# Shifting buffers in SBUF: the moving operands of the feed-forward matmuls stand 64 bytes off the weights modulo 128

## The chip, the core and the metric

The kernel runs on one core of one Trainium2 chip. Its time is the device time of one execution in microseconds (us), and lower is better. Before the change three runs gave a median of 1083.28 us (1083.07 to 1083.41). All work stands in one program with five instruction streams: TensorE (PE in the profile, its weight loads apart as PEld), VectorE (DVE), ScalarE (ACT), GpSimd (POOL) and SyncE (SP), which issues the DMAs.

## The reference

An attention layer with a compressive memory feeds two feed-forward layers:

```python
# attention: B, H, S, D = 4, 8, 576, 64
local   = softmax(causal(q @ k.T / sqrt(D))) @ v
mem_out = (phi(q) @ M_prev) / (phi(q) . z_prev + 1e-6)
x = g * mem_out + (1 - g) * local            # 2304 tokens x 512
# layer 1: d_model 512, d_ff 2048
h = x @ moe_w_in
g = where(h >= 1, h, where(h <= -1, 0, (h + 1) ** 2 / 4))
x = g @ moe_w_out
# layer 2
h = x @ moe2_w_in
g = max(h, 0) + alpha * min(h, 0)
out = g @ moe2_w_out                         # 2304 x 512, float32
```

## The kernel before

The first part, to about 335 us, is the attention: 16 pairs of heads, each with score matmuls, a softmax on DVE and ACT, transposes on TensorE and the products with v. In its loops each pair also loads a slice of the first layer's weights and splits it. The second part is the two feed-forward layers, and there TensorE does nearly all the work.

A feed-forward operand is held as two float32r numbers, a rounded one (`_hi`) and the rest (`_lo`), and a product is three matmuls: hi*hi, hi*lo and lo*hi. The 2304 tokens go in five blocks, four of 512 (`NB`) and a short one of 256. In a block the loop runs over 16 tiles `f` of the hidden dimension. For each tile `hidden` (L823 in the profile) runs 4 chunks x 3 matmuls. The stationary operand (the weights that LDWEIGHTS puts into the array) is a 128x128 piece of `w_hi` or `w_lo`, and the moving operand (which streams through) is a chunk of `x_hi` or `x_lo` of 512 columns. ACT, DVE and POOL make `g_hi` and `g_lo` from the result. Three tiles later `project` (L877) runs 4 x 3 matmuls on them. In layer 1 the weights `w_hi`, `w_lo` are stationary and `g` moves. In layer 2 it is the other way round: 128 columns of `g` are stationary and 512 columns of the weights move.

The weights of tiles 0 to 11 ("early") lie in `w_hi` and `w_lo`, those of tiles 12 to 15 ("late") in `w_hi_late` and `w_lo_late`. In the profile's names `y<-g_hi,w_lo_late` is a matmul whose moving operand is `g_hi` and whose stationary one is a piece of `w_lo_late`.

SBUF tensors are put one after another in the order in which `keep` (for the whole program) and `sb` (for one part) ask for them; each takes its size rounded up to 32 bytes per partition. So the byte address of each buffer follows from the list. Within the buffers of the feed-forward every tile, chunk and slot starts at a multiple of 512 bytes, so each operand keeps its buffer's address modulo 128:

| buffer | before: address, mod 128 | after: address, mod 128 |
|---|---|---|
| w_hi, w_lo | 53376, 102528: 0 | unchanged: 0 |
| x_hi, x_lo | 151680, 159872: 0 | 151744, 159936: 64 |
| g_hi, g_lo | 174304, 180448: 96 | 174400, 180544: 64 |
| w_hi_late, w_lo_late | 186592, 202976: 96 | 186752, 203136: 0 |
| attention operands of TensorE (q_in, k_in, phi, v_in, m_in, q_diag, kphiT, prob, prT, ident, ident16, hide16) | all 96 | all 64 |

Distance of the moving operand from the stationary one, modulo 128:

| matmuls | before | after |
|---|---|---|
| hidden, early tiles, both layers | 0 - 0 = 0 | 64 |
| hidden, late tiles, both layers | 0 - 96 = 32 | 64 |
| project, layer 1, early tiles | 96 - 0 = 96 | 64 |
| project, layer 1, late tiles | 96 - 96 = 0 | 64 |
| project, layer 2, early tiles | 0 - 96 = 32 | 0 - 64 = 64 |
| project, layer 2, late tiles | 96 - 96 = 0 | 0 - 64 = 64 |
| attention | 0 | 0 |

Of the kernel before, what the change touches and what calls it, by code (L numbers as in the profile page):

```python
# [14 lines left out]
F32 = mybir.dt.float32  # L15
# [6 lines left out]
P = 128  # L22
# [35 lines left out]
def after(eng, sem, count):  # L58

    if not isinstance(count, int) or count > 0:  # L60
        eng.wait_ge(sem, count)


def fused_kernel(nc, q, k, v, M_prev, z_prev, beta, w1_in, w1_out, w2_in, w2_out, alpha, out):
# [10 lines left out]
    with top:  # L75
        def sem(name):
            return top.enter_context(nc.semaphore(name))

        def keep(name, shape, dt):
            return top.enter_context(nc.sbuf_tensor(name, shape, dt))  # L80
# [2 lines left out]
        xT_flat = xT[:].rearrange("p c t -> p (c t)")  # L83
        w_hi = keep("w_hi", [P, EARLY, WT], F32R)
        w_lo = keep("w_lo", [P, EARLY, WT], F32R)
        x_hi = keep("x_hi", [P, KC, NB], F32R)
        x_lo = keep("x_lo", [P, KC, NB], F32R)
        half_col = keep("half_col", [P, 1], F32)
        alpha_in = keep("alpha_in", [P, FT], F32)

        w_raw_in = sem("w_raw_in")
# [4 lines left out]
        with ExitStack() as ctx:  # L96
            def sb(name, shape, dt=F32):
                return ctx.enter_context(nc.sbuf_tensor(name, shape, dt))
# [645 lines left out]
        with ExitStack() as ctx:  # L744
# [8 lines left out]
            g_raw = sb("g_raw", [P, 2, NB])  # L753
            g_hi = sb("g_hi", [P, G_RING, NB], F32R)
            g_lo = sb("g_lo", [P, G_RING, NB], F32R)
            w_hi_late = sb("w_hi_late", [P, FT - EARLY, WT], F32R)
            w_lo_late = sb("w_lo_late", [P, FT - EARLY, WT], F32R)
            w_stage = sb("w_stage", [P, 2, WT])
# [7 lines left out]
            s_half = sem("s_half")  # L766
# [8 lines left out]
            def weights(f):  # L775
                return (w_hi[:, f], w_lo[:, f]) if f < EARLY else (w_hi_late[:, f - EARLY], w_lo_late[:, f - EARLY])
# [6 lines left out]
            def size(b):  # L783

                return SHORT if isinstance(b, int) and b == BLOCKS - 1 else NB
# [14 lines left out]
            def rest_of_x(dve, layer, b, chunks=range(KC)):  # L800

                t = size(b)
                for c in chunks:
                    dve.wait_ge(s_xhi[layer], KC * b + c + 1)
                    dve.tensor_tensor(x_lo[:, c, 0:t], xT[:, c, bass.ds(NB * b, t)],
                                      x_hi[:, c, 0:t].bitcast(F32), ALU.subtract).then_inc(s_xlo[layer], 1)
# [43 lines left out]
            def blocks_of(eng, step):  # L850

                step(0, True, False)
                with eng.Fori(1, BLOCKS - 1) as b:
                    step(b, False, False)
                step(BLOCKS - 1, False, True)
# [102 lines left out]
                    blocks_of(pool, block_of(layer))  # L958

            def feed_vector(dve):  # L960
                dve.memset(half_col[:], 0.5).then_inc(s_half, 1)
                def fill(n):

                    layer, f = FILLS[n]
                    hi, lo = weights(f)
                    dve.wait_ge(s_stage[n % 2], 32 * (n // 2 + 1))
                    if layer == 1:
                        dve.wait_ge(s_out[0], FT * (BLOCKS - 1) + f + 1)
                    dve.tensor_copy(hi, w_stage[:, n % 2, :]).then_inc(s_wfill_hi, 1)
                    dve.wait_ge(s_wfill_hi, n + 1)  # L970
                    dve.tensor_tensor(lo, w_stage[:, n % 2, :], hi.bitcast(F32), ALU.subtract)\
                       .then_inc(s_wfill, 1)

                def activate(layer, b, f):
                    n = FT * b + f
                    t = size(b)
                    h = hid[:, f % RING, 0:t]
                    dve.wait_ge(s_h[layer], n + 1)
                    after(dve, s_g[layer], n)
                    if layer == 0:  # L980

                        dve.tensor_scalar(part[:, 0:t], h, -1.0, 1.0, ALU.max, ALU.min).then_inc(s_part[0], 1)  # L982
                        dve.wait_ge(s_square[0], n + 1)
                        after(dve, s_glo[0], n - 1)
                        dve.tensor_tensor(g_raw[:, f % 2, 0:t], h, part[:, 0:t], ALU.max).then_inc(s_g[0], 1)  # L985
                    else:

                        dve.tensor_scalar(part[:, 0:t], h, 0.0, alpha_in[:, f:f + 1], ALU.min, ALU.mult)\  # L988
                           .then_inc(s_part[1], 1)
                        dve.wait_ge(s_part[1], n + 1)  # L990
                        after(dve, s_glo[1], n - 1)
                        dve.scalar_tensor_tensor(g_raw[:, f % 2, 0:t], h, 0.0, part[:, 0:t],
                                                 ALU.max, ALU.add).then_inc(s_g[1], 1)

                def block_of(layer):
                    def step(b, first, last):
                        if not first:
                            rest_of_x(dve, layer, b)
                        for f in range(FT):
                            activate(layer, b, f)  # L1000
                            if layer == 0 and first and 4 <= f < 4 + LATE:
                                fill(f - 4)
                            if layer == 0 and last and f >= 3 and f % 2 == 1:
                                fill(LATE + f // 2 - 1)
                            if layer == 1 and first and 1 <= f <= FT - SOON:
                                fill(LATE + SOON + f - 1)
                        if layer == 0 and last:
                            rest_of_x(dve, 1, 0)
                    return step

                blocks_of(dve, block_of(0))
                dve.wait_ge(s_alpha, 16)
                dve.wait_ge(s_glo[0], FT * BLOCKS)
                blocks_of(dve, block_of(1))

        with nc.Block() as block:

            @block.sync
            def _(sp):
                attend_sync(sp)  # L1020
                feed_sync(sp)

            @block.gpsimd
            def _(pool):
                attend_gpsimd(pool)
                feed_gpsimd(pool)

            @block.scalar
            def _(act):
                attend_scalar(act)  # L1030
                feed_scalar(act)

            @block.vector
            def _(dve):
                attend_vector(dve)
                feed_vector(dve)

            @block.tensor
            def _(pe):
                attend_tensor(pe)  # L1040
                feed_tensor(pe)
# [20 lines left out]
```

## Time and profile before

| | |
|---|---|
| median of 3 runs | 1083.28 us (1083.07 to 1083.41) |
| profiled execution: span from the first to the last instruction | 1081.8 us |
| what lies around the span (1083.28 less 1081.8) | 1.5 us |
| PE busy | 1063.8 us, 98%, 5434 matmuls |
| PEld, DVE, ACT, POOL busy | 76%, 47%, 35%, 27% |
| granted TensorE clock | 1.00 over the whole span |
| first feed-forward matmul | at 272.8 us |

The profile gives one execution. Its own device time is not listed beside the span, so the median stands for it. A matmul's duration overlaps with the next one's, since matmuls are pipelined: one of 512 columns is listed with about 0.39 us, while the next starts some 0.23 us later. What counts for the time is the distance from one start to the next, called the step in this document.

### The profile page before, as it was taken

How to read it: one execution, taken by the hardware profiler on the slowest of the kernel's cores; microseconds unless marked ns; L12 is line 12 of the kernel's file. 1: busy time of each engine (PE TensorE's matmuls, PEld its weight loads, DVE VectorE, ACT ScalarE, POOL GpSimd, SP SyncE). 2: the span in 40 equal slices, each digit the busy share in tenths (PEclk: the TensorE clock that was granted, in tenths of full speed). 3: DMA queues.
4: the chain of work that ended last, by engine and by line, in shares of the span. 5: the costliest groups of instructions: out<-in, count | busy, mean ns of one | idle time of the engine just before them, and what ended most of it. 6: DMA issues, size and time to landing. Idle time of an engine off the chain costs nothing.

```text
span 1081.8 us, 16242 instructions
## 1 busy us (share of the span) xinstructions
PE 1063.8 (98%) x5434; PEld 824.8 (76%) x5434; DVE 504.5 (47%) x977; ACT 376.3 (35%) x820; POOL 295.9 (27%) x230
## 2 busy tenths in 40 slices
PE   8999999999999999999999999999999999999998
PEld 5655565555788888888888899888888888888897
DVE  7788888887442322332332256752322322232232
ACT  5776676677422422332232233111211211211121
POOL 4243434431222222132222222322222122122222
PEclk9999999999999999999999999999999999999999
DMA  4333333331120000000000002310100100010010
GB/s 92 70 100 88 91 98 90 80 94 17 39 79 1 1 1 1 0 0 0 0 0 0 0 22 96 98 59 0 39 1 1 39 0 0 0 39 0 0 40 20
DMA packets 88613, 37.75 MB, mean 35 GB/s; under 512 B 63744, under 2 KB 82176, under 8 KB 88576
## 3 DMA queue, kind: packets, MB, share of 16 engines
q1 hardware_dynamic: 88576, 37.25, 12.6%
q8 instruction: 23, 0.38, 0.1%
q14 instruction: 14, 0.11, 0.0%
HBM read 32.52 MB, written 4.72 MB: 34 GB/s over the span
## 4 chain that ended last, share of the span: by engine, by line
PE 90%; DVE 4%; ACT 3%; issue 2%; SPq 0%; DMA 0%; ACTq 0%; DVEq 0%; POOL 0%
PE y L877 37%; PE hid L823 37%; PE score L626 5%; PE turn L639 4%; PE acc L658 3%; ACT prob L312 2%; DVE total_eps L480 2%; PE acc L648 1%; PE score L586 1%; DVE prob L491 1%; PE turn L586 1%; ACT prT L323 1%; PE turn L604 0%; DMA z_in<-in_z_prev 0%; DVE total_inv L485 0%
## 5 line engine op out<-in xcount | busy, mean ns | idle before, releaser
L952 POOL TENSOR_TENSOR g_lo<-g_raw,g_hi 128x512 fp32r<-128x512 f32 (+1 forms) x160 | 193.0, 1206 | 625.7 <-ACT g_hi L935 625.7
L935 ACT ACTIVATE g_hi<-g_raw 128x512 fp32r<-128x512 f32 (+1 forms) x160 | 94.3, 589 | 400.5 <-PE y L877 352.0
L823 PE MATMUL hid<-x_hi,w_hi 128*128 128x512 f32 (+1 forms) x480 | 177.6, 370 | 0.0
L823 PE MATMUL hid<-x_lo,w_hi 128*128 128x512 f32 (+1 forms) x480 | 177.5, 370 | 0.0
L823 PE MATMUL hid<-x_hi,w_lo 128*128 128x512 f32 (+1 forms) x480 | 176.7, 368 | 0.0
L988 DVE TENSOR_SCALAR part<-hid,alpha_in 128x512 f32<-128x512 f32 (+1 forms) x80 | 55.8, 697 | 246.7 <-PE hid L823 246.7
L982 DVE TENSOR_SCALAR part<-hid 128x512 f32<-128x512 f32 (+1 forms) x80 | 51.0, 637 | 191.0 <-PE hid L823 190.3
L929 ACT ACTIVATE part<-part,half_col 128x512 f32<-128x512 f32 (+1 forms) x80 | 54.5, 682 | 161.2 <-DVE part L982 160.9
L823 PEld LDWEIGHTS hid<-x_hi,w_hi 128*128 128x128 f32 x480 | 90.4, 188 | 17.0 <-ACT prob L312 0.2
L823 PEld LDWEIGHTS hid<-x_lo,w_hi 128*128 128x128 f32 x480 | 90.4, 188 | 15.9
L823 PEld LDWEIGHTS hid<-x_hi,w_lo 128*128 128x128 f32 x480 | 90.5, 189 | 15.8
L626 PE MATMUL score<-kphiT,q_diag 128*128 128x64 f32 (+7 forms) x320 | 100.5, 421 | 0.0
L312 ACT ACTIVATE prob<-score,low 128x64 f32<-128x64 f32 (+2 forms) x144 | 76.2, 531 | 58.2 <-DVE low L469 58.0
L877 PE MATMUL y<-g_hi,w_lo 128*128 128x512 f32 (+1 forms) x240 | 89.7, 374 | 0.0
L877 PE MATMUL y<-g_lo,w_hi 128*128 128x512 f32 (+1 forms) x240 | 89.7, 374 | 0.0
L877 PE MATMUL y<-g_hi,w_hi 128*128 128x512 f32 (+1 forms) x240 | 89.4, 373 | 0.0
L877 PE MATMUL y<-w_hi,g_hi 128*128 128x512 f32 x216 | 85.7, 397 | 0.0
L877 PE MATMUL y<-w_lo,g_hi 128*128 128x512 f32 x216 | 85.5, 396 | 0.0
L877 PE MATMUL y<-w_hi,g_lo 128*128 128x512 f32 x216 | 85.5, 396 | 0.0
L985 DVE TENSOR_TENSOR g_raw<-hid,part 128x512 f32<-128x512 f32 (+1 forms) x80 | 51.0, 638 | 66.2 <-ACT part L929 66.2
L491 DVE TENSOR_SCALAR prob<-prob,total_inv,rest 128x64 f32<-128x64 f32 (+2 forms) x144 | 77.1, 583 | 4.0 <-DVE total_inv L485 1.3
L469 DVE TENSOR_REDUCE low<-score 128x1 f32<-128x64 f32 (+2 forms) x144 | 67.4, 485 | 23.6 <-PE score L630 22.7
(100 smaller groups left out, 1698.7 us busy)
## 6 DMA issues: line engine op xcount, KB each, us to landing
w_stage<-in_moe_w_in SPq DMA_DIRECT2D x20, 256.0 KB, 2.7
w_stage<-in_moe_w_out SPq DMA_DIRECT2D x20, 256.0 KB, 3.0
q_in<-in_q SPq DMA_DIRECT2D x32, 128.0 KB, 2.5
k_in<-in_k SPq DMA_DIRECT2D x32, 128.0 KB, 2.4
v_in<-in_v SPq DMA_DIRECT2D x32, 128.0 KB, 2.4
out<-w_stage SPq DMA_DIRECT2D x4, 1024.0 KB, 4.2
w_raw<-in_moe_w_in SPq DMA_DIRECT2D x12, 256.0 KB, 2.7
w_raw<-in_moe_w_out SPq DMA_DIRECT2D x12, 256.0 KB, 2.9
```

Source lines behind the costliest of these rows:

```text
L312: act.activation(prob[:, PROB_AT[i]:PROB_AT[i] + n], score[:, at:at + n], ACT.Exp, bias=low[:, i:i + 1], scale=-1.0, accum_out=total[:, i: ...
L469: dve.tensor_reduce(low[:, i:i + 1], score[:, at:at + D * (i + 1)], AX.X, ALU.min).then_inc(s_low, 1)
L491: dve.tensor_scalar(tile, tile, total_inv[:, i:i + 1], rest2[:, bass.ds(hp, 1)], ALU.mult, ALU.mult).then_inc(s_scaled, 1)
L626: pe.matmul(score[:, at + lo:at + hi], q_diag[:, i, :], kT[:, lo:hi], start=True, stop=hi < n)
L823: mm = pe.matmul(hid[:, f % RING, 0:size(b)], wgt[:, at], x[:, c, 0:size(b)], start=c == 0 and wgt is hi and x is x_hi, stop=c == KC - 1 a ...
L877: mm = pe.matmul(dst, left, right, start=f == 0 and k == 0, stop=f == FT - 1 and k == 2)
L929: act.activation(part[:, 0:t], part[:, 0:t], ACT.Square, bias=half_col[:, 0:1], scale=0.5).then_inc(s_square[0], 1)
L935: act.activation(g_hi[:, f % G_RING, 0:t], g_raw[:, f % 2, 0:t], ACT.Copy)\
L952: pool.tensor_tensor(g_lo[:, f % G_RING, 0:t], g_raw[:, f % 2, 0:t], g_hi[:, f % G_RING, 0:t].bitcast(F32), ALU.subtract)\
L982: dve.tensor_scalar(part[:, 0:t], h, -1.0, 1.0, ALU.max, ALU.min).then_inc(s_part[0], 1)
L985: dve.tensor_tensor(g_raw[:, f % 2, 0:t], h, part[:, 0:t], ALU.max).then_inc(s_g[0], 1)
L988: dve.tensor_scalar(part[:, 0:t], h, 0.0, alpha_in[:, f:f + 1], ALU.min, ALU.mult)\
```

## The change

Two paddings of 64 bytes are put in, and `half_col` takes 64 bytes in place of 4 (32 with rounding). Its column 0 is still the only one written and read. The instructions of all five engines are the same in kind, shape, order and waits as before, so no order is shown; only addresses differ, as in the tables above.

```diff
         w_hi = keep("w_hi", [P, EARLY, WT], F32R)
         w_lo = keep("w_lo", [P, EARLY, WT], F32R)
+        keep("x_pad", [P, 16], F32)
         x_hi = keep("x_hi", [P, KC, NB], F32R)
         x_lo = keep("x_lo", [P, KC, NB], F32R)
-        half_col = keep("half_col", [P, 1], F32)
+        half_col = keep("half_col", [P, 16], F32)
         alpha_in = keep("alpha_in", [P, FT], F32)
...
             g_raw = sb("g_raw", [P, 2, NB])
             g_hi = sb("g_hi", [P, G_RING, NB], F32R)
             g_lo = sb("g_lo", [P, G_RING, NB], F32R)
+            sb("late_pad", [P, 16])
             w_hi_late = sb("w_hi_late", [P, FT - EARLY, WT], F32R)
             w_lo_late = sb("w_lo_late", [P, FT - EARLY, WT], F32R)
             w_stage = sb("w_stage", [P, 2, WT])
...
             def feed_vector(dve):
-                dve.memset(half_col[:], 0.5).then_inc(s_half, 1)
+                dve.memset(half_col[:, 0:1], 0.5).then_inc(s_half, 1)
```

## Rows read from the trace of the kernel before

**Rows 1.** The page: PE's busy time, and the granted clock in 40 slices.
```profile
PE 1063.8 (98%) x5434; PEld 824.8 (76%) x5434; DVE 504.5 (47%) x977; ACT 376.3 (35%) x820; POOL 295.9 (27%) x230
PEclk9999999999999999999999999999999999999999
```
**Rows 2.** The page: the chain that ended last, by engine, by line.
```profile
PE 90%; DVE 4%; ACT 3%; issue 2%; SPq 0%; DMA 0%; ACTq 0%; DVEq 0%; POOL 0%
PE y L877 37%; PE hid L823 37%; PE score L626 5%; PE turn L639 4%; PE acc L658 3%; ACT prob L312 2%; DVE total_eps L480 2%; PE acc L648 1%; PE score L586 1%; DVE prob L491 1%; PE turn L586 1%; ACT prT L323 1%; PE turn L604 0%; DMA z_in<-in_z_prev 0%; DVE total_inv L485 0%
```
**Rows 3.** Waits: who waited for whom, us in total, times, longest.
```profile
DVE part L988 <- PE hid L823: 246.7, 78, 6.5
```
**Rows 4.** Timeline of PE, layer 2, project, late tiles: start us, duration us, what.
```profile
844.49 0.39 PE L877 MATMUL y<-w_hi_late,g_hi 128*128 128x512 f32 x1
...
855.14 0.40 PE L877 MATMUL y<-w_lo_late,g_hi 128*128 128x512 f32 x1
```
**Rows 5.** Timeline of PE, layer 2, hidden, early tile 3: its 12 matmuls.
```profile
774.96 0.39 PE L823 MATMUL hid<-x_hi,w_hi 128*128 128x512 f32 x1
...
777.45 0.39 PE L823 MATMUL hid<-x_hi,w_lo 128*128 128x512 f32 x1
```
**Rows 6.** Timeline of PE, layer 2, project, early tile 11: 12 matmuls.
```profile
838.87 0.40 PE L877 MATMUL y<-w_hi,g_hi 128*128 128x512 f32 x1
...
841.45 0.40 PE L877 MATMUL y<-w_lo,g_hi 128*128 128x512 f32 x1
```
**Rows 7.** Groups of PE by form: count | busy us, mean ns. Distances 32, 96.
```profile
L877 PE MATMUL y<-w_hi,g_hi 128*128 128x512 f32 x216 | 85.7, 397 | 0.0
L877 PE MATMUL y<-w_lo,g_hi 128*128 128x512 f32 x216 | 85.5, 396 | 0.0
L877 PE MATMUL y<-w_hi,g_lo 128*128 128x512 f32 x216 | 85.5, 396 | 0.0
L877 PE MATMUL y<-g_hi,w_lo 128*128 128x512 f32 x192 | 76.2, 397 | 0.0
L877 PE MATMUL y<-g_lo,w_hi 128*128 128x512 f32 x192 | 76.1, 397 | 0.0
L877 PE MATMUL y<-g_hi,w_hi 128*128 128x512 f32 x192 | 76.0, 396 | 0.0
L823 PE MATMUL hid<-x_hi,w_lo_late 128*128 128x512 f32 x128 | 50.8, 397 | 0.0
L823 PE MATMUL hid<-x_hi,w_hi_late 128*128 128x512 f32 x128 | 50.7, 396 | 0.0
L823 PE MATMUL hid<-x_lo,w_hi_late 128*128 128x512 f32 x128 | 50.6, 395 | 0.0
```
**Rows 8.** The same view, distance 0 (one row of three for each late project).
```profile
L823 PE MATMUL hid<-x_hi,w_hi 128*128 128x512 f32 x384 | 150.5, 392 | 0.0
L823 PE MATMUL hid<-x_lo,w_hi 128*128 128x512 f32 x384 | 150.3, 391 | 0.0
L823 PE MATMUL hid<-x_hi,w_lo 128*128 128x512 f32 x384 | 149.6, 389 | 0.0
L877 PE MATMUL y<-w_hi_late,g_lo 128*128 128x512 f32 x72 | 28.0, 389 | 0.0
L877 PE MATMUL y<-g_hi,w_hi_late 128*128 128x512 f32 x64 | 24.9, 389 | 0.0
```
**Rows 9.** Timeline of PE, layer 2, short block, hidden: 12 matmuls of 256 columns.
```profile
1056.76 0.28 PE L823 MATMUL hid<-x_hi,w_hi 128*128 128x256 f32 x1
...
1058.08 0.28 PE L823 MATMUL hid<-x_hi,w_lo 128*128 128x256 f32 x1
```
**Rows 10.** The by-form view: 256 columns, distances 0 and 32.
```profile
L823 PE MATMUL hid<-x_hi,w_hi 128*128 128x256 f32 x96 | 27.1, 282 | 0.0
L823 PE MATMUL hid<-x_hi,w_lo_late 128*128 128x256 f32 x32 | 9.0, 280 | 0.0
```
**Rows 11.** Timeline of PEld: the weight load issued during the matmul at 844.49.
```profile
844.49 0.19 PEld L877 LDWEIGHTS y<-w_hi_late,g_lo 128*128 128x128 f32 x1
```

## The prediction

> **What bounds the kernel now.** I read the page first. TensorE is busy for 98% of the span at the full granted clock [rows 1], and the chain that ended last runs 90% over PE, 74% over the two feed-forward lines alone [rows 2]. Then the waits: the longest ones that concern the feed-forward are those of the other engines for PE, and DVE alone waited 246.7 us for one layer's hidden tiles [rows 3]. So in the feed-forward nothing delays TensorE. Its time there is the number of matmuls times the step from one start to the next. There are 3744: 3168 of 512 columns and 576 of 256.
>
> Next, the step, in the timeline. Where the late weights of layer 2 move past g, which stands at the same address modulo 128, 47 steps take 855.14 - 844.49 = 10.65 us: 226.6 ns each [rows 4]. Early hidden tiles, also at distance 0: 2.49 us for 11 steps, 226.4 ns [rows 5]. But the early weights of layer 2, 96 bytes from g, take 2.58 us for 11 steps, 234.5 ns [rows 6]. Engine, shape, type, clock and number of weight loads are the same in both. The durations in the groups by form tell the same for the whole trace. At distance 32 or 96 the groups have means of 395 to 397 ns [rows 7]; at distance 0 they have 389, with two at 391 and 392 [rows 8]. A duration is modelled, but it is the step plus the same 163 ns in both kinds (389 less 226.6, and 397 less 234.5), so differences of durations may be used as differences of steps.
>
> **The change part by part.** The instructions and waits are the same; only addresses move. In the attention all operands of TensorE go from 96 to 64 together, so every distance there stays 0: cost 0. If its matmuls felt the absolute address, the bound would be the spread in rows 7 of 8 ns on each, 5434 - 3744 = 1690 of them, 13.5 us either way; in rows 5 and rows 4 operands at 0 and operands at 96 have the same step, so I take 0. The wider `half_col` adds no work: column 0 alone is written and read. Copies and DMAs of the buffers move by 64 to 160 bytes. DVE, ACT and POOL have spans of idle time before each tile [rows 3], which hide some tens of ns on an operation; were that cover gone, DVE's wait is what would shrink, and PE would wait only after its 246.7 us are used up. If PE gets faster they are called sooner, by about 0.1 us in 5.6 us for a pair of tiles, far from using it up.
>
> What is left is the step in the feed-forward, where all distances become 64. No row of before has distance 64. First what can be removed: the excess of the present mix over 389 ns, group by group.
> - Layer 2, project, early [rows 7]: 216 x (8 + 7 + 7) ns = 4.75 us.
> - Layer 1, project, early [rows 7]: 192 x (8 + 8 + 7) ns = 4.42 us.
> - Hidden, late [rows 7]: 128 x (8 + 7 + 6) ns = 2.69 us.
> - Hidden, early [rows 8]: 384 x (3 + 2 + 0) ns = 1.92 us. These are themselves at distance 0; the excess is in tiles that follow a project at distance 96 or 32, as the undisturbed ones have the 226.4 ns of rows 5. If the disturbance goes, this goes too.
> - Late projects [rows 8]: under 0.1 us each, together 0.1 us.
> - Blocks of 256 columns: at distance 0 they step 1.32 us in 11, 120 ns [rows 9], and their durations are 282 and 280 ns at distance 0 and 32 [rows 10]. Nothing to gain.
>
> Sum: 13.9 us, if distance 64 steps as distance 0 does.
>
> Does it? The settled step is 226.6 ns for 512 columns and 120 for 256. The difference, 106.6 ns, is 256 columns at the upper clock level of 2.4 GHz, so on top of the columns (213.3 and 106.7 ns) there are 13.3 ns for each matmul, whichever the width. That is the time in which 32 columns pass, and 32 columns of four bytes are 128 bytes of a partition. Distances 32 and 96 cost the same within 1 ns, and they are the same modulo 64. A pattern that repeats every 64 bytes fits all that the rows show (0: 226.6; 32 and 96: 234) and makes 64 equal to 0. One that repeats only every 128 bytes and is symmetric also fits, and then 64 is free: better than 0, or the worst of all.
>
> Bounds for it: from below 213.3 and 106.7 ns, the columns alone, which makes 13.3 ns x 3744 = 49.9 us less than the sum's result. From above 240 ns, the longest step that rows 6 and their neighbours have at 10 ns resolution, 13.4 x 3168 = 42.4 us more. I take the value of rows 4 and 5, 226.6 ns, since of the two patterns it is the one that has a row with its number.
>
> Forecast: 1081.8 - 13.9 = 1067.9 us for the span, 1.5 us around it, so 1069.4 us, 1.3% below the median of 1083.3.
>
> Here a rule speaks against the change. The rows show that a weight load is issued at the moment at which its predecessor's matmul starts and is listed for 0.19 us [rows 4, 11], so both read SBUF together, and that the relation of their addresses is worth 8 ns [rows 6, 4]. The Trainium skill (TensorE: Matmul & The Clock Gate, Step-by-step: what each phase is for) says that TensorE has two independent SBUF read ports, and that loading the next tile's weights takes no read bandwidth from the running matmul. By that rule alone an offset would be worth nothing and the time would stay at 1083.3; the trace disagrees in its 8 ns, and the rule's case is the third rival below.
>
> **The rivals.**
>
> 1. *Any distance but 0 costs.* The weight load and the stream go smoothly only when they start on the same phase, and 64 disturbs as 32 and 96 do. For it: three groups at two distances cost alike [rows 7], and only distance 0 is quick [rows 8]. Against it: the step at 32 would hardly equal that at 96 to 1 ns if the disturbance didn't repeat. Place: all 3168 matmuls of 512 columns. Price: the average excess of rows 7 is (4.75 + 4.42 + 2.69) us / 1608 = 7.4 ns; 3168 x 7.4 ns = 23.4 us over the quick case, 1069.4 + 23.4 = 1092.8 us, slower by 9.5. It decides from a mean step of 226.6 + 13.9 us / 3168 = 231.0 ns on; above that the kernel is slower than before.
>
> 2. *Distance 64 keeps both reads apart.* At distance 0 the 13.3 ns may be collisions that only come regularly, and half of 128 bytes away some or all vanish. For it: 13.3 ns is more than nothing, and is the same for both widths [rows 4, 9], as befits a weight load of fixed length. Against it: no distance so far goes below the quick step. Taking half of the 13.3 ns, 6.7: 3744 x 6.7 ns = 25.1 us less, 1044.3 us. All of it would give the lower bound, 1019.5.
>
> By the Trainium skill (TensorE: Matmul & The Clock Gate, Back-to-back issue gap) warm matmuls follow each other in N/2.4 + 2.5 ns, an estimate of 215.8 ns for 512 columns. The rows have none so short; were it reached here the time would be near 1069.4 - 3744 x 10.8 ns = 1029 us.
>
> 3. *The change doesn't do what it says.* The 8 ns hang on something else that goes with these groups, such as which buffers are read or where the results go, and not on addresses modulo 128. Then the step stays as it is: 1083.3 us. For it: the slower groups are particular buffers. Against it: in layer 2 the same matmul on the same g is slow with early weights and quick with late ones, and in the hidden tiles it is the other way round, late slow and early quick [rows 7, 8]. It is the relation that goes with the step, not the buffer.
>
> **How the numbers follow.** Forecast (64 acts as 0): 0.45. Rival 1: 0.25. Rival 2: 0.20. Rival 3: 0.10. The forecast's own range is 1067 to 1072. For 8 times in 10 the range must reach to rival 1, with a few us beyond its 1092.8, and down to half of rival 2: 1044 to 1095. That leaves out half of rival 2 (0.10) and the dearer part of rival 1 (0.08). A change of 0.2% (2.2 us) is about the least that a measurement of this kernel tells from none. Faster by more: the forecast and rival 2, 0.65. Within: most of rival 3, 0.08. Slower by more: rival 1 and the rest, 0.27.
>
> **What the profile after would show.** If I am right, every 512-column group of both feed-forward lines has a mean of 389 ns, 12 steps make 2.72 us in hidden and in project, early and late, and the groups of 256 columns stay at 280 to 283. The span from the first feed-forward matmul to the last then shrinks by 13.9 us, and that first matmul still starts at 272.8 us. Rival 1 shows 396 ns everywhere, the late projects of rows 4 too. Rival 2 shows fewer than 389, and fewer than 282 in rows 10's groups. Rival 3 shows the same two levels in the same groups. A first matmul that starts later or earlier by more than 1 us, or attention groups with other means, would show that the absolute address counts, which I cost at nothing. The prediction is wrong if the mean step at distance 64 isn't within 1 ns of 226.6.

## The result, and the profile after

The changed kernel takes 1079.13 us (1078.96 to 1079.32, 5 runs) against 1083.29 us for the kernel before on the same chip: 4.2 us or 0.4% less, ratio 0.996 with a 95% interval of 0.9949 to 0.9971. The forecast was 1069.4 us. The sign was right and the size was not: the gain is 30% of the 13.9 us.

The page after, its busy times and the granted clock (these answer to rows 1), and the chain that ended last (rows 2):

```profile
PE 1059.0 (98%) x5434; PEld 822.0 (76%) x5434; DVE 504.1 (47%) x977; ACT 376.0 (35%) x820; POOL 296.9 (28%) x230
PEclk9999999999999999999999999999999999999999
...
PE y L879 37%; PE hid L825 37%; PE score L627 5%; PE turn L640 4%; PE acc L659 3%; ACT prob L313 2%; DVE total_eps L481 2%; PE acc L649 1%; PE score L587 1%; DVE prob L492 1%; PE turn L587 1%; ACT prT L324 1%; PE turn L605 0%; DMA z_in<-in_z_prev 0%; DVE total_inv L486 0%
```

TensorE is 4.8 us less busy, the other engines' busy times moved by at most 1.0 us, and the chain is the same (L825 and L879 are the former L823 and L877). The span is 1077.3 us, 4.5 less. From the first feed-forward matmul to the last it is 800.6 us against 804.8, and 0.3 us went from the attention ahead of it.

The groups of PE by form, after: count | busy us, mean ns of one. First those of [rows 7], then those of [rows 8], then the 256-column ones of [rows 10]:

```profile
L879 PE MATMUL y<-w_hi,g_lo 128*128 128x512 f32 x216 | 84.9, 393 | 0.0
L879 PE MATMUL y<-w_hi,g_hi 128*128 128x512 f32 x216 | 84.6, 392 | 0.0
L879 PE MATMUL y<-w_lo,g_hi 128*128 128x512 f32 x216 | 84.4, 391 | 0.0
L879 PE MATMUL y<-g_hi,w_lo 128*128 128x512 f32 x192 | 75.9, 396 | 0.0
...
L825 PE MATMUL hid<-x_hi,w_lo_late 128*128 128x512 f32 x128 | 50.3, 393 | 0.0
...
L825 PE MATMUL hid<-x_hi,w_lo 128*128 128x512 f32 x384 | 151.0, 393 | 0.0
L825 PE MATMUL hid<-x_hi,w_hi 128*128 128x512 f32 x384 | 150.7, 393 | 0.0
L825 PE MATMUL hid<-x_lo,w_hi 128*128 128x512 f32 x384 | 150.1, 391 | 0.0
...
L879 PE MATMUL y<-w_hi_late,g_lo 128*128 128x512 f32 x72 | 28.3, 393 | 0.0
L879 PE MATMUL y<-w_lo_late,g_hi 128*128 128x512 f32 x72 | 28.0, 389 | 0.0
L879 PE MATMUL y<-g_hi,w_hi_late 128*128 128x512 f32 x64 | 25.3, 395 | 0.0
...
L825 PE MATMUL hid<-x_hi,w_hi 128*128 128x256 f32 x96 | 26.8, 279 | 0.0
L879 PE MATMUL y<-g_hi,w_lo 128*128 128x256 f32 x48 | 13.3, 276 | 0.0
```

Of the eighteen groups of 512 columns only one has the 389 ns that I forecast for all, `y<-w_lo_late,g_hi`; the other two matmuls of the same products have 392 and 393. The groups with long steps came down (397 to 392 in project of layer 2), but those with short steps went up: the late projects from 389 to 391 on average in layer 2 and to 395 in layer 1, hidden early from 390.7 to 392.3 on average. The timeline of PE after shows it by starts, over the same 48 late projects of layer 2 as [rows 4], and of layer 1:

```profile
841.13 0.39 PE L879 MATMUL y<-w_hi_late,g_hi 128*128 128x512 f32 x1
...
851.90 0.39 PE L879 MATMUL y<-w_lo_late,g_hi 128*128 128x512 f32 x1
...
442.68 0.39 PE L879 MATMUL y<-g_hi,w_hi_late 128*128 128x512 f32 x1
...
453.64 0.39 PE L879 MATMUL y<-g_hi,w_lo_late 128*128 128x512 f32 x1
```

10.77 us in 47 steps is 229.1 ns in layer 2 (226.6 before), and 10.96 us, 233.2 ns, in layer 1. So one distance modulo 128 has at least two steps. The steps of the whole trace, from start to start, group by group ("excess" is over 226.67 ns for 512 columns and 120.0 for 256):

| matmuls | before, ns | after, ns | excess before, us | excess after, us |
|---|---|---|---|---|
| hidden early, 512 | 229.2, 227.6 (layers 1, 2) | 229.2, 230.0 | 2.0 | 3.4 |
| hidden late, 512 | 233.6, 234.2 | 229.2, 230.4 | 2.8 | 1.2 |
| project layer 1 early, late | 234.3, 226.9 | 232.4, 233.1 | 4.5 | 4.6 |
| project layer 2 early, late | 234.0, 226.9 | 229.7, 229.1 | 4.8 | 2.5 |
| 256 columns: hidden; project of layer 1 | 119.3; 120.0 | 117.8; 113.7 | -0.3 | -2.0 |
| sum | | | 13.7 | 9.6 |

4.1 us, the measured gain. I had not forecast the last row: 1.8 of the 4.1 us come from the 576 matmuls of 256 columns.

### The profile page after: what moved, and what is told of

Read it like the earlier page. It is cut to its first block, busy times and chain, and to the rows that moved or that the text cites. A ratio compares the mean times of both kernels' runs of the same rounds, so it can differ in the third digit from the quotient of the medians.

```text
span 1077.3 us, 16242 instructions
## 1 busy us (share of the span) xinstructions
PE 1059.0 (98%) x5434; PEld 822.0 (76%) x5434; DVE 504.1 (47%) x977; ACT 376.0 (35%) x820; POOL 296.9 (28%) x230
## 4 chain that ended last, share of the span: by engine, by line
PE 90%; DVE 4%; ACT 3%; issue 2%; SPq 0%; DMA 0%; ACTq 0%; DVEq 0%; POOL 0%
PE y L879 37%; PE hid L825 37%; PE score L627 5%; PE turn L640 4%; PE acc L659 3%; ACT prob L313 2%; DVE total_eps L481 2%; PE acc L649 1%; PE score L587 1%; DVE prob L492 1%; PE turn L587 1%; ACT prT L324 1%; PE turn L605 0%; DMA z_in<-in_z_prev 0%; DVE total_inv L486 0%
## 5 line engine op out<-in xcount | busy, mean ns | idle before, releaser
L825 PE MATMUL hid<-x_hi,w_lo 128*128 128x512 f32 (+1 forms) x480 | 177.8, 370 | 0.0
L825 PE MATMUL hid<-x_hi,w_hi 128*128 128x512 f32 (+1 forms) x480 | 177.6, 370 | 0.0
L825 PE MATMUL hid<-x_lo,w_hi 128*128 128x512 f32 (+1 forms) x480 | 176.9, 369 | 0.0
L825 PEld LDWEIGHTS hid<-x_lo,w_hi 128*128 128x128 f32 x480 | 90.1, 188 | 16.7
L825 PEld LDWEIGHTS hid<-x_hi,w_hi 128*128 128x128 f32 x480 | 90.2, 188 | 16.6 <-ACT prob L313 0.2
L825 PEld LDWEIGHTS hid<-x_hi,w_lo 128*128 128x128 f32 x480 | 90.1, 188 | 16.0
L879 PE MATMUL y<-g_hi,w_lo 128*128 128x512 f32 (+1 forms) x240 | 89.2, 372 | 0.0
L879 PE MATMUL y<-g_lo,w_hi 128*128 128x512 f32 (+1 forms) x240 | 89.0, 371 | 0.0
L879 PE MATMUL y<-g_hi,w_hi 128*128 128x512 f32 (+1 forms) x240 | 88.9, 371 | 0.0
L879 PE MATMUL y<-w_hi,g_lo 128*128 128x512 f32 x216 | 84.9, 393 | 0.0
L879 PE MATMUL y<-w_hi,g_hi 128*128 128x512 f32 x216 | 84.6, 392 | 0.0
L879 PE MATMUL y<-w_lo,g_hi 128*128 128x512 f32 x216 | 84.4, 391 | 0.0
```

Of the source, the lines that this page charges most:

```text
L825: mm = pe.matmul(hid[:, f % RING, 0:size(b)], wgt[:, at], x[:, c, 0:size(b)], start=c == 0 and wgt is hi and x is x_hi, stop=c == KC - 1 a ...
L879: mm = pe.matmul(dst, left, right, start=f == 0 and k == 0, stop=f == FT - 1 and k == 2)
```

## The experiments

Eleven kernels tell the theories apart. All compute the same with the same instructions in the same order on every engine; only addresses differ. Theory A, the first one after the result, gives each distance modulo 128 a step of its own. Theory C, which came after the first four runs, takes the distance modulo 256 or more.

**All distances 0 modulo 128, at two absolute places.**

```diff
-        half_col = keep("half_col", [P, 1], F32)
+        half_col = keep("half_col", [P, 16], F32)    # e1_dist0: this alone
...
+        keep("w_pad", [P, 16], F32)                  # e2_dist0_at64: this too
         w_hi = keep("w_hi", [P, EARLY, WT], F32R)
```

> Before, with half_col widened to 64 bytes and no other padding: x, g and the late weights all stand at 0 modulo 128, as the early weights do, so every distance is 0. Theory A (each distance modulo 128 has a step of its own: 226.7 ns at 0, 234 at 32 and 96, 230.6 at 64 for 512 columns): every group of 512 columns has the mean duration of 389 ns and the 256-column ones 282; 13.7 us less than before, 1069.5 us, and 9.6 us less than the changed kernel. Theory B (the slow groups are slow by the buffers they read or by what runs around them, and the gain of the change was a by-product of moving everything): about 1079 to 1083 us, with groups at 392 to 397 ns left.

> As e1_dist0, with 64 bytes more ahead of w_hi, so that all operands of TensorE stand at 64 modulo 128 and every distance is still 0. Theory A (only the distance counts): the same as e1_dist0 within 1 us, 1069.5 us. Rival (the absolute place modulo 128 counts, 64 is the dear one): every 512-column group above 389 ns, up to the 230.6 ns step of the changed kernel, 1079 us or more.

Measured: 1080.80 us (1080.72 to 1081.22) and 1080.88 us (1080.71 to 1081.12), the kernel before at 1083.12: ratio 0.9978 (0.9969 to 0.9987) for both. Theory A asked for 1069.5, 11 us less, so it falls. Theory B's 1079 to 1083 fits, and stays open until the run that decides. Timeline of PE of e1_dist0, layer 1: project of an early tile, then the late ones of tiles 13 to 15.

```profile
392.56 0.40 PE L877 MATMUL y<-g_hi,w_hi 128*128 128x512 f32 x1
...
395.12 0.39 PE L877 MATMUL y<-g_hi,w_lo 128*128 128x512 f32 x1
...
445.29 0.39 PE L877 MATMUL y<-g_hi,w_hi_late 128*128 128x512 f32 x1
...
453.23 0.40 PE L877 MATMUL y<-g_hi,w_lo_late 128*128 128x512 f32 x1
```

232.7 ns (2.56 us, 11 steps) against 226.9 (7.94 us, 35 steps), both at distance 0 modulo 128. The first has 120960 bytes between g_hi and w_hi, which is 128 modulo 256; the second has 12288, which is 0. Hidden late is at 128 too and steps 232.4 to 233.0. That is theory C: the period is 256, or more. The two kernels' steps agree group by group within 0.1 ns, with all operands 64 bytes further on in e2_dist0_at64, so the absolute place counts for nothing.

**Other distances modulo 128.** x and g begin 8 or 4 numbers into buffers that are 128 bytes larger, so that they stand 32 or 16 bytes off the weights modulo 128.

```diff
-        x_hi = keep("x_hi", [P, KC, NB], F32R)
+        x_hi = shifted(keep("x_hi", [P, 32 + KC * NB], F32R), KC, X_OFF)   # x_lo, g_hi, g_lo likewise
...
+def shifted(flat, parts, off):
+    return flat[:, off:off + parts * NB].rearrange("p (c n) -> p c n", c=parts)
```

> All weights at 0 modulo 128, x and g at 32 by an offset of 8 numbers inside a buffer that is 128 bytes larger. Distance 32 in hidden and in project of layer 1, 96 in project of layer 2. Theory A: the 3168 matmuls of 512 columns step 234 ns, 7.4 ns over the step at distance 0: 23.4 us over e1_dist0, 1092.9 us. Rival (a distance is only dear where neighbours have another, in the changes between hidden and project): near e1_dist0 plus the changes, under 1075 us.

> As e3_dist32 with an offset of 4 numbers: distance 16 (112 in project of layer 2). No row so far has it. If the step grows evenly from 0 to 32: 230.3 ns, about 11.5 us over e1_dist0, 1081 us. If any distance but 0 is as dear as 32: 1092.9 us. If what counts is a place in units of 32 bytes or more, so that 16 is still the same unit: 1069.5 us.

Measured: 1087.62 us (1087.52 to 1087.84), ratio 1.0041 (1.0027 to 1.0054), and 1082.16 us (1082.06 to 1082.63), ratio 0.9991 (0.9982 to 1.0). Neither fits a level for each distance modulo 128: e3_dist32 steps between 231.0 and 233.8 ns where 234 was asked for. Modulo 256 the two kernels are mixtures. The 128 bytes in each buffer put `x_lo` and `g_lo` 128 bytes off `x_hi` and `g_hi`, so of the three matmuls of every product two stand at one distance and one at another: 32 with 160 and 96 with 224 in e3_dist32, 16 with 144 and 112 with 240 in e4_dist16. Their means are levels of no single distance. They don't contradict theory C, and that is all they show.

**All distances 0, and all 256, modulo 512.** The run that decides.

```diff
+            sb("g_pad", [P, 96])                     # e5_dist0_of_512: with half_col at 64 bytes, this alone
             g_hi = sb("g_hi", [P, G_RING, NB], F32R)
...
+        keep("x_pad", [P, 64], F32)                  # e6_dist256: and these two
         x_hi = keep("x_hi", [P, KC, NB], F32R)
...
+            sb("late_pad", [P, 64])
             w_hi_late = sb("w_hi_late", [P, FT - EARLY, WT], F32R)
```

> e1_dist0 with 384 bytes of padding ahead of g_hi, so that the moving and the stationary operand are a multiple of 512 bytes apart everywhere. In e1_dist0 the groups that stayed slow (hidden late, project early, steps of 232 to 233 ns) have distance 128 or 384 modulo 512, and those at 226.7 ns have 0. Theory C (the step depends on the distance modulo 256 or 512, and 0 is the quick one): every 512-column group at 389 ns, 11.4 us less than e1_dist0, 1069.4 us. Rival D (the slow groups of e1_dist0 were slow by which buffers or which turn of work they belong to, and 0 modulo 128 is all that the addresses do): 1080.8 us again.

> Every distance is 256 modulo 512. If the pattern repeats every 256 bytes, as e5_dist0_of_512: 1069.4 us under theory C. If it repeats every 512 bytes, 256 is a level of its own, and the steps of 3168 matmuls at up to 234 ns would make it up to 23 us longer, 1092. Under rival D: 1080.8 us.

Measured: 1069.93 us (1069.66 to 1070.15), ratio 0.9877 (0.9860 to 0.9893), and 1069.69 us (1069.67 to 1070.06), ratio 0.9875 (0.9859 to 0.9892), before at 1083.19. Theory C holds and rival D falls; 256 is as good as 0 modulo 512, so for the quick distance at least the pattern repeats every 256 bytes. The groups by form of e5_dist0_of_512, and its early project of the same tile as above by the timeline:

```profile
L824 PE MATMUL hid<-x_hi,w_hi 128*128 128x512 f32 x384 | 149.7, 390 | 0.0
...
L878 PE MATMUL y<-w_hi,g_hi 128*128 128x512 f32 x216 | 84.2, 390 | 0.0
...
L878 PE MATMUL y<-g_hi,w_lo 128*128 128x512 f32 x192 | 74.7, 389 | 0.0
L824 PE MATMUL hid<-x_hi,w_hi_late 128*128 128x512 f32 x128 | 49.8, 389 | 0.0
...
390.69 0.39 PE L878 MATMUL y<-g_hi,w_hi 128*128 128x512 f32 x1
...
393.18 0.39 PE L878 MATMUL y<-g_hi,w_lo 128*128 128x512 f32 x1
```

389 or 390 ns in every group of 512 columns, 226.4 ns a step (2.49 us, 11 steps). This is the profile that I had forecast for the changed kernel, and the time is the forecast one (1069.4) within 0.6 us. The sum over the groups was right for a kernel whose distances are all 0 modulo 256; the changed kernel is not that one.

**All sixteen distances in one trace.** The weight tile f is shifted by 16 f bytes.

```diff
-        w_hi = keep("w_hi", [P, EARLY, WT], F32R)
+        w_hi = keep("w_hi", [P, EARLY * (WT + STEP) + 16], F32R)           # STEP = 4 numbers
...
-                return (w_hi[:, f], w_lo[:, f]) if f < EARLY else ...
+                if f < EARLY:
+                    return tuple(w[:, f * (WT + STEP):f * (WT + STEP) + WT] for w in (w_hi, w_lo))
```

> The weight tile f is shifted by 16 f bytes, x and g stand at 64 modulo 256 and tile 0 at 128, so that hidden and project of layer 1 have distances 192, 176, ... 0, 240, 224, 208 modulo 256 for f = 0 to 15, and project of layer 2 their negatives. One trace shows the step of all 16 distances. Theory C with period 256: f = 12 (distance 0) steps 226.7 ns once settled, all others more, between 229 and 235; with the levels seen so far (231.1 at 16, 233.3 at 32, 229.6 at 64, 234 at 96, 232.7 at 128 and 192) a mean near 232, 17 us of excess, 1086 us. Rival: a distance not tried yet lies under 226.7 ns, and then it is the place for the operands.

Measured: 1085.80 us (1085.63 to 1086.06), ratio 1.0021 (1.0011 to 1.0031), the expected 1086. Timeline of PE, layer 1, hidden: tile 10 (distance 32), tile 11 (distance 16), tile 12 (distance 0), where of tile 12 the fifth matmul and the last stand after its first:

```profile
413.17 0.40 PE L828 MATMUL hid<-x_hi,w_hi 128*128 128x512 f32 x1
...
415.74 0.39 PE L828 MATMUL hid<-x_hi,w_lo 128*128 128x512 f32 x1
...
418.72 0.39 PE L828 MATMUL hid<-x_hi,w_hi 128*128 128x512 f32 x1
...
421.23 0.40 PE L828 MATMUL hid<-x_hi,w_lo 128*128 128x512 f32 x1
...
424.22 0.40 PE L828 MATMUL hid<-x_hi,w_hi_late 128*128 128x512 f32 x1
...
425.15 0.39 PE L828 MATMUL hid<-x_lo,w_hi_late 128*128 128x512 f32 x1
...
426.74 0.39 PE L828 MATMUL hid<-x_hi,w_lo_late 128*128 128x512 f32 x1
```

2.57 us in 11 steps (233.6 ns), 2.51 us in 11 (228.2), and in tile 12 four steps of 232.5 ns (0.93 us) and then seven of 227.1 (1.59 us): the step needs a few matmuls to settle after a tile at another distance. The last six steps of each tile in blocks 2 to 4, in ns (18 steps each; the sixth runs to the first matmul of the next tile, which stands at another distance):

| distance modulo 256 | 0 | 16 | 32 | 48 | 64 | 80 | 96 | 112 |
|---|---|---|---|---|---|---|---|---|
| hidden, layer 1 | 227.2 | 228.7 | 232.9 | 231.7 | 229.3 | 230.0 | 233.0 | 232.6 |
| project, layer 1 | 226.7 | 228.1 | 234.4 | 231.8 | 228.7 | 229.2 | 232.8 | 233.3 |
| project, layer 2 | 226.7 | 231.3 | 233.2 | 232.5 | 230.0 | 230.7 | 233.3 | 230.0 |

| distance modulo 256 | 128 | 144 | 160 | 176 | 192 | 208 | 224 | 240 |
|---|---|---|---|---|---|---|---|---|
| hidden, layer 1 | 231.3 | 233.1 | 234.4 | 232.3 | 232.6 | 233.2 | 232.9 | 232.7 |
| project, layer 1 | 230.8 | 232.3 | 233.8 | 231.8 | 232.5 | 232.8 | 232.9 | 228.1 |
| project, layer 2 | 233.8 | 233.5 | 234.3 | 230.7 | 233.3 | 234.9 | 232.9 | 238.5 |

No distance goes under 226.7 ns, and 0 is the quick one in all three. The levels also tell why the changed kernel is where it is: modulo 256 its hidden tiles and project of layer 2 stand at 64 (229 to 230 ns), its project of layer 1 at 192 (232.5), and its groups step 229.1 to 230.4 and 232.4 to 233.1. Near 0 the table is not clean: the same distance 240 has 228.1 in project of layer 1 and 238.5 in project of layer 2, where the roles of g and the weights are exchanged.

**The first part of the change alone.**

```diff
+        keep("x_pad", [P, 16], F32)
         x_hi = keep("x_hi", [P, KC, NB], F32R)
...
         alpha_in = keep("alpha_in", [P, FT], F32)
+        keep("x_tail", [P, 48], F32)
```

> The first part of the change alone: x_pad, and 192 bytes after alpha_in that put g and the late weights back to the place modulo 256 that they had before. Modulo 256 only the distances of hidden change: early tiles 0 to 64, late tiles 160 to 224. Theory C, with the steps settled in e10_scan16 (64: 229.3 to 230.0, 224: 233 ns; 256 columns: 117.8 and 118): hidden early 1152 x (230.0 - 228.4) = +1.8 us, hidden late about -0.4, the 288 early matmuls of 256 columns x (117.8 - 119.7) = -0.5; sum +0.9, 1084.1 us, so that the padding of x by itself gains nothing, and the changed kernel's 4.2 us are all from g and the late weights. Rival (the gain of the changed kernel lies in taking x off the early weights, the largest group): 1079 to 1081 us.

Measured: 1084.05 us (1083.85 to 1084.71), the kernel before at 1083.64 in these runs, ratio 1.0004 (0.9995 to 1.0013). As theory C has it: the padding of x gains nothing, since it takes the largest group off the best distance (hidden early: 229.2 to 229.5 ns in layer 1 and 227.6 to 231.7 in layer 2, 571 and 576 matmuls, 2.5 us more) and gives back about 2.0: 0.4 in the late hidden tiles, 0.7 in the early project of layer 1 that follows them, and 1.0 in the 256-column hidden ones. The time is the expected 1084.1, in part by luck: the loss in hidden early was 2.5 in place of 1.8 us, and two of the gains were larger than expected: 0.7 us, where none was, and 1.0 in place of 0.5. The first part alone gains nothing; the changed kernel has its gain only with g and the late weights moved as well.

**The short block at a distance of its own.** Matmuls of 256 columns were quickest in project of layer 1 of the changed kernel. Its timeline, hidden and then project of the same short block:

```profile
643.77 0.28 PE L825 MATMUL hid<-x_hi,w_hi 128*128 128x256 f32 x1
...
645.07 0.28 PE L825 MATMUL hid<-x_hi,w_lo 128*128 128x256 f32 x1
645.19 0.28 PE L879 MATMUL y<-g_hi,w_hi 128*128 128x256 f32 x1
...
646.44 0.28 PE L879 MATMUL y<-g_hi,w_lo 128*128 128x256 f32 x1
```

1.30 us in 11 steps (118.2 ns) at distance 64, and 1.25 us (113.6) at 192. Three kernels put the short block's operands into their 512-column tiles with a lead, the rest being e5_dist0_of_512:

```diff
+            def x_at(b):
+                lead = SHORT_OFF if size(b) == SHORT else 0      # e8: 48 numbers for x and g
+                return slice(lead, lead + size(b))               # e9: x 16, g 48; e12: x 48, g 16
...
-                        mm = pe.matmul(hid[:, f % RING, 0:size(b)], wgt[:, at], x[:, c, 0:size(b)],
+                        mm = pe.matmul(hid[:, f % RING, 0:size(b)], wgt[:, at], x[:, c, x_at(b)],
```

> e5_dist0_of_512, and in the short block of 256 columns x (both layers) and g (layer 1) stand 192 bytes into their tiles, so that its matmuls of 256 columns have distance 192. In the changed kernel, 256-column matmuls at distance 192 (project of layer 1) step 113.7 ns, those at 64 (hidden) 117.8 ns, against 120.0 at distance 0. If the distance modulo 256 sets the step in hidden as in project: 576 x 6.3 ns = 3.6 us less than e5_dist0_of_512, 1065.8 us. If hidden has a step of its own at this distance, such as 117.8: 192 x 6.3 + 384 x 2.2 ns = 2.1 us less, 1067.3 us. Under rival D: about 1078.

> e8_short192 with x of the short block 64 bytes into its tiles and g still 192, as in the changed kernel, whose 256-column matmuls step 117.8 ns in hidden and 113.7 in project of layer 1. If a change of distance between hidden and project puts project on the lower level: 192 x 4.1 ns = 0.8 us less than e8_short192, 1067.5 us. If 113.7 in the changed kernel came from something else: the same time as e8_short192, 1068.3 us, every 256-column matmul at 117.8 ns.

> e8_short192 with g of the short block 64 bytes into its slot in place of 192, x at 192. In e10_scan16 the 256-column hidden matmuls of the one tile at distance 192 step 114.0 ns, where e8_short192 steps 117.8 at the same distance in all tiles. If two patterns exist at this distance and a change of distance ahead of each hidden tile selects the quick one: 384 x 3.8 ns = 1.5 us less than e8_short192, 1066.8 us. If the pattern is carried over from what ran before the block: 1068.3 us, 117.8 ns again.

Measured: 1068.29 us (1068.09 to 1068.65), 1068.73 us (1068.53 to 1068.93) and 1069.06 us (1068.76 to 1069.28); ratios 0.9862, 0.9863 and 0.9865 to the kernel before, intervals 0.985 to 0.988. e8_short192 beats e5_dist0_of_512 by 1.6 us: 1.2 from a step of 117.8 ns in all its 576 matmuls of 256 columns, and 0.4 from those of 512 that no longer have to settle. So a distance other than 0 pays here, but no group of these three kernels reached 113.7. Its timeline, hidden in the short block of layer 1, at distance 192:

```profile
637.33 0.28 PE L834 MATMUL hid<-x_hi,w_hi 128*128 128x256 f32 x1
...
638.63 0.28 PE L834 MATMUL hid<-x_hi,w_lo 128*128 128x256 f32 x1
```

1.30 us in 11 steps. The distance is that of the rows at 645.19 above, and the step is not. In e10_scan16 the 256-column hidden matmuls at 192 step 114.0 ns again, and those of project of layer 1 at the same distance 118.2. The clearest case is in the trace of e11_x_only64, in one group at one distance, 64: hidden in the short block of layer 2, tile 3 and then tile 4. Between the two runs the first project of the block.

```profile
1038.03 0.28 PE L825 MATMUL hid<-x_hi,w_hi 128*128 128x256 f32 x1
...
1039.33 0.28 PE L825 MATMUL hid<-x_hi,w_lo 128*128 128x256 f32 x1
...
1040.84 0.28 PE L825 MATMUL hid<-x_hi,w_hi 128*128 128x256 f32 x1
...
1042.09 0.28 PE L825 MATMUL hid<-x_hi,w_lo 128*128 128x256 f32 x1
```

1.30 us in 11 steps (117.8 ns by the unrounded starts) and 1.25 us (113.4 ns); tiles 1 and 2 are like tile 3, tiles 5 to 11 like tile 4. So one distance has two patterns, each of which lasts over many matmuls. That what ran before selects one of them fits this, but no run isolates it, and my two tries at selecting the quick one, each with its own guess in the expectation, failed. e8_short192 is the quickest of all kernels here, 10.8 us under the changed kernel.

## Why the prediction was right or wrong

- *TensorE's step times the number of matmuls sets the time, nothing else waits.* Right. Over all layouts, from 1068 to 1088 us, the other engines' busy times stayed within 1.4 us, and the differences of the steps summed to those of the times (13.7 - 9.6 = 4.1 us here).
- *The attention costs nothing.* Right within 0.3 us: the first feed-forward matmul starts at 272.5 us in place of 272.8. All but four of its groups keep their means within 1 ns. Of the four, `score<-ident,k_in` went from 296 to 286 ns, but it stands at 296 again in e8_short192, where the attention has moved too, so no run ties it to the addresses.
- *A duration is the step plus the same time everywhere.* Good for the average of three matmuls of a product, not for a single group: `y<-w_lo_late,g_hi` kept its 389 ns while the step of its products rose to 229.1 ns.
- *What can be removed is 13.9 us, "if distance 64 steps as distance 0 does".* The sum is right: e5_dist0_of_512 removed 13.3.
- *"A pattern that repeats every 64 bytes fits all that the rows show ... and makes 64 equal to 0."* This is the step that failed. The step goes by the distance modulo 256, and there 64 and 192 have levels of their own. The 3162 undelayed steps from matmuls of 512 columns average 230.3 ns after, where 226.6 was taken: 11.6 us of excess stayed in place of 0.
- *I reduced all addresses modulo 128.* That came before the failed step and hid it: under this reduction project of layer 1 and of layer 2 looked alike, at 64, while modulo 256 they are at 192 and 64. The rows of before could not contradict it: the undisturbed groups at 0 modulo 128 happened to be 0 modulo 256 too, and those with the long step, at 32 and 96 modulo 128 were at 160, 96 and 160.
- *256 columns: "Nothing to gain".* Wrong: 1.8 us of the gain is there. It was argued from durations at the distances of before, and 64 and 192 had none. Rows 10 themselves had a hint: the late hidden matmuls are listed with 280 ns against 282, and their steps in the trace of before are 118.3 ns on average, not 120.
- *Rival 1 (any distance but 0 costs as much as 32)* was the nearer mechanism: 64 modulo 128 does cost, at half the price, 3.7 ns in place of 7.4, which is a mean of about 3 ns at 64 modulo 256 and 6 ns at 192. I had set the point from which the kernel is slower than before at a mean of 231.0 ns; the measured 230.3 and the short block's 2 us put the result just on the faster side. That the forecast had the sign right is owed to these two sizes, not to its mechanism.
- *Rival 2 (64 keeps the reads apart)* doesn't hold: no distance of sixteen is under 226.7 ns for 512 columns. For 256 columns steps under 120.0 do occur, 117.8 and 113.7; whether because reads are kept apart isn't shown.
- *Rival 3 (the change doesn't do what it says)* is refuted by e1_dist0 with e5_dist0_of_512, where one padding ahead of g_hi moves the same matmuls from 232.7 to 226.7 ns.

The Trainium skill (TensorE: Matmul & The Clock Gate, Step-by-step: what each phase is for) gives TensorE two independent SBUF read ports and says that loading the next weights takes no read bandwidth from the running matmul. By that alone a padding would change nothing; here the measurement decides otherwise, 13.3 us between the kernel before and e5_dist0_of_512, whose instructions are the same. That the reads themselves collide, and in which part of the memory, the runs don't show. Open too is whether the load of the next weights or that of the present ones sets the step, since in these kernels both have nearly always the same distance, and what in the past of a stream selects one of two patterns.

My range, 1044 to 1095 us, held the time, but as a range of two signs; the likeliest case's own range, 1067 to 1072, did not.

## What to carry to other kernels

Where TensorE is bound by back-to-back matmuls with a new weight load each (float32r and 512 columns here; no other type was run), compute for each group the difference of the moving and the stationary operand's SBUF address modulo 256 and make it 0 with padding: here that is 1.2% for 32 + 384 bytes per partition and no instruction. Read the step from start to start by group first; one sort of matmul with two steps is the sign. Before an address is reduced modulo something, test the modulus: two groups that agree under it and differ in time refute it, and groups that agree in both prove little.

## What the runs showed that I had not expected

- Relation, not place: with all operands moved by 64 bytes together every group keeps its step within 0.1 ns, and the two times are 1080.80 and 1080.88 us.
- At distance 0 modulo 256 a disturbed stream settles to 226.7 ns in about eight steps (236, 224, 231, 236, 228, 233, 230, 227 ns in e1_dist0, layer 2, hidden tile 5), and then stays. At other distances it goes round a fixed series: 232, 226, 229 at 64, 236 and 231 at 192, both in the changed kernel.
- The distance doesn't settle it alone: at 16 in e10_scan16 the series is 229, 229, 226 (mean 228) in project of layer 1 and 235, 230, 227, 235 (231) in layer 2, where g is stationary, and matmuls of 256 columns have two steps at 192 (113.7 and 117.8 ns) and two at 64 (113.4 and 117.8).
- The best distance depends on the width: for 512 columns it is 0, while matmuls of 256 columns step 120.0 ns at 0 and 117.8 or less at 64 and at 192.
